# Attention with merged strided copies of q and k, and row sums of two groups inverted together

**Trace summary.** The page is one execution under the profiler, slowest core; times in us unless marked ns, Lnnn a source line. Parts: engine busy times, 40 slices in busy tenths (PEclk is TensorE's granted clock), DMA queues, the critical chain, the costliest instruction groups (busy, mean ns, idle before and its releaser), DMA issues.

```text
span 593.1 us, 10093 instructions
## 1 busy us (share of the span) xinstructions
PE 573.8 (97%) x3171; PEld 455.4 (77%) x3172; DVE 315.4 (53%) x743; ACT 227.2 (38%) x709; POOL 153.7 (26%) x170
## 2 busy tenths in 40 slices
PE   5999999999999999999999999999999999999995
PEld 4777777777888788888888878888888888545884
DVE  5999999876666665666566641473613003012110
ACT  3788888743333333443434333203203203210011
POOL 5666666641100021223422210100300300311002
PEclk9999999999999999999999999999999999999999
DMA  9667777400000062000000000000392200460001
GB/s 180 156 163 173 174 175 186 98 21 19 18 18 19 18 238 99 19 18 19 34 18 18 18 19 19 32 1 1 141 402 94 86 0 1 161 236 26 0 1 67
DMA packets 68876, 47.21 MB, mean 80 GB/s; under 512 B 54744, under 2 KB 56760, under 8 KB 68848
## 3 DMA queue, kind: packets, MB, share of 16 engines
q1 hardware_dynamic: 64560, 40.49, 23.6%
q0 software_dynamic: 1920, 5.77, 2.7%
q10 hardware_dynamic: 2368, 0.59, 0.6%
HBM read 37.40 MB, written 9.96 MB: 80 GB/s over the span
## 4 chain that ended last, share of the span: by engine, by line
PE 91%; DVE 5%; DMA 2%; issue 1%; POOL 0%; ACT 0%; ACTq 0%; POOLq 0%; DVEq 0%
PE bank L601 17%; PE pair L601 16%; PE pair L1108 14%; PE bank L1121 7%; PE pair L1121 6%; PE pair L734 5%; PE pair L762 3%; PE pair L1178 3%; PE pair L718 3%; PE bank L1778 2%; PE pair L1756 2%; PE pair L732 2%; PE bank L745 2%; PE pair L1003 2%; PE bank L1017 2%; PE bank L1198 1%
## 5 line engine op out<-in xcount | busy, mean ns | idle before, releaser
L1651 POOL TENSOR_TENSOR rstd<-ln_small 128x1 f32 (+1 forms) x18 | 25.4, 1410 | 169.2 <-DVE ln_small L669 169.2
L1074 POOL DMA_INDIRECT out<-work,lead_sidx x18 | 18.9, 1049 | 189.8 <-ACT work L1067 155.2
L601 PE MATMUL pair<-w_hi,x_hi 128*128 128x512 f32 x144 | 58.6, 407 | 0.1
L601 PE MATMUL pair<-w_hi,x_lo 128*128 128x512 f32 x144 | 56.4, 392 | 0.0
L601 PE MATMUL bank<-w_hi,lnT_hi 128*128 128x512 f32 x144 | 56.3, 391 | 0.0
L601 PE MATMUL pair<-w_lo,x_hi 128*128 128x512 f32 x144 | 56.1, 390 | 0.0
L601 PE MATMUL bank<-w_lo,lnT_hi 128*128 128x512 f32 x144 | 56.0, 389 | 0.0
L601 PE MATMUL bank<-w_hi,lnT_lo 128*128 128x512 f32 x144 | 56.0, 389 | 0.0
L1056 DVE SCALAR_TENSOR_TENSOR lead_h<-pair,lead_h 128x512 fp32r<-128x512 f32 x18 | 12.5, 692 | 73.3 <-ACT lead_h L1052 73.3
L1108 PE MATMUL pair<-big_x,lead_hi 128*128 128x512 f32 x128 | 50.2, 392 | 0.1
L1108 PE MATMUL pair<-big_x,lead_lo 128*128 128x512 f32 x128 | 49.8, 389 | 0.0
(11 more groups left out here) (275 smaller groups left out, 1273.4 us busy)
## 6 DMA issues: line engine op xcount, KB each, us to landing
entry<-in_moe_w SPq DMA_DIRECT2D x12, 1024.0 KB, 8.5
arena<-in_q SPq DMA_DIRECT2D x32, 144.0 KB, 2.9
x_dram<-work SPq DMA_DIRECT2D x18, 256.0 KB, 2.0
arena<-in_moe_w SPq DMA_DIRECT2D x8, 512.0 KB, 7.4
arena<-in_k SPq DMA_DIRECT2D x28, 144.0 KB, 3.1
arena<-in_v SPq DMA_DIRECT2D x16, 144.0 KB, 2.3
work<-in_v SPq DMA_DIRECT2D x16, 135.0 KB
arena<-in_moe_w_in SPq DMA_DIRECT2D x8, 256.0 KB, 3.3
```

Source lines behind the costliest of these rows:

```text
L601: ins = pe.matmul(ps[:, cols], a, b, start=first and n == 1, stop=last and n == 3 * len(lhs))
L1074: pool.indirect_dma_start(out=out, out_offset=bass.IndirectOffsetOnAxis(ap=lead_sidx[:, tile:tile + 1], axis=0), in_=lead_y[tile % 2], in_ ...
L1651: pool.tensor_tensor(rstd[:, bass.ds(t, 1)], var_eps, minus_half, ALU.pow).then_inc(rstd_ready, 1)
```

**Starting point.**

| what | value |
|---|---|
| time, median of 3 runs | 594.94 us (594.88 to 595.42) |
| the profiled execution | 594.89 us |
| its span | 593.1 us |
| TensorE busy | 573.8 us (97%) |
| VectorE busy | 315.4 us (53%) |
| ScalarE busy | 227.2 us (38%) |
| GpSimd busy | 153.7 us (26%) |

**Computes.**

```python
# q, k, v: 4 x 8 heads x 576 tokens x 64, float32
scores = scale * np.matmul(q, k.transpose(0, 1, 3, 2))
rel = pos[:, None] - pos[None, :]
mask_local = (rel >= 0) & (rel < 32)                               # heads 0-3
mask_strided = (rel >= 0) & (pos[None, :] % 32 == pos[:, None] % 32)  # heads 4-7
scores = np.where(masks, scores, -1e9)
scores = scores - np.max(scores, axis=-1, keepdims=True)
attn = np.exp(scores)
attn = attn / (np.sum(attn, axis=-1, keepdims=True) + 1e-09)
out = np.matmul(attn, v)
# then: x @ w_in, softmax-weighted unit, layer norm, @ w_out, then top-1 experts
```

**Modification.** For strided heads the two copies per piece of q or k become one, which reads 35 columns for every 32: the source pattern overlaps, and the three surplus columns fill places that no matmul reads. The surplus columns after the last token are set to zero once. The row sums and inverses get a place for each of the six groups, in one array, and one add and one reciprocal, at the odd group, serve that group and the even one before it. GpSimd waits accordingly.

```diff
--- before.py
+++ after.py
@@ -41,6 +41,7 @@
     GROUPS = [(True, [0, 1]), (True, [2, 3]), (True, [4, 5]), (False, [0, 1]), (False, [2, 3]), (False, [4])]
     NG = len(GROUPS)
     PART = 2 * JR
+    OVER = RMAX * ST - STRIDE
     assert JT // 2 * PART == S and PART % STRIDE == 0
     NI = B * H // 4
     SCALE = D ** -0.5
@@ -102,9 +103,6 @@
         g_row = sb("g_row", FF)
         wg = sb("wg", KC * STRIDE)
         neg_max = [sb(f"neg_max{b}", 4) for b in range(2)]
-        row_stats = sb("row_stats", 6 * 4)
-        row_sum = [row_stats[:, b * 4:(b + 1) * 4] for b in range(3)]
-        row_inv = [row_stats[:, b * 4:(b + 1) * 4] for b in range(3, 6)]
 
 
         at = [0]
@@ -119,6 +117,9 @@
         q_raw = [q_raw_all[:, i * 2 * JT * D:(i + 1) * 2 * JT * D] for i in (0, 1)]
         k_raw = [q_raw_all[:, i * 2 * JT * D:(i + 1) * 2 * JT * D] for i in (2, 3)]
         v_loc = take(2 * JT * D)
+        row_stats = take(2 * NG * 4)
+        row_sum = [row_stats[:, g * 4:(g + 1) * 4] for g in range(NG)]
+        row_inv = [row_stats[:, (NG + g) * 4:(NG + g + 1) * 4] for g in range(NG)]
         v_str = work[:, 2 * FF:2 * FF + 2 * ST * D]
         q_T = [take(S), take(ST * SR)]
         k_T = [take(2 * (S + STRIDE)), take(2 * ST * SR)]
@@ -240,6 +241,7 @@
         consts = sem("consts")
         mask_ready = sem("mask_ready")
         zeroed = sem("zeroed")
+        over_zeroed = sem("over_zeroed")
         in_turned = sem("in_turned")
         q_out = sem("q_out")
         k_out = sem("k_out")
@@ -362,9 +364,9 @@
             if kind == 0:
                 return [(cols[:, m * PART:(m + 1) * PART], ps[:, 0:PART])]
             full = cols.rearrange("p (t s a) -> p a s t", t=ST, s=RMAX)[:, m * PART // STRIDE:(m + 1) * PART // STRIDE]
-            turned = ps[:, 0:PART].rearrange("p (a r) -> p a r", r=STRIDE)
-            return [(full[:, :, 0:RMIN, :], turned[:, :, 0:RMIN * ST].rearrange("p a (s t) -> p a s t", t=ST)),
-                    (full[:, :, RMIN, 0:STRIDE - RMIN * ST], turned[:, :, RMIN * ST:STRIDE])]
+            one = ps[:, 0:1]
+            return [(full, bass.AP(tensor=one.tensor, offset=one.offset,
+                                   ap=[one.ap[0], [STRIDE, PART // STRIDE], [ST, RMAX], [1, ST]]))]
 
         def v_tile(local, t, hh):
             rows = P if local else NA * RES[t]
@@ -562,8 +564,8 @@
                 rows, keys = rows_keys(g)
                 n = 2 * len(tiles)
                 block = probs[g % 3][0:rows, 0:n * keys].rearrange("p (n c) -> p n c", n=n)
-                pool.wait_ge(inverted, NG * i + g + 1)
-                pool.tensor_tensor(block, block, row_inv[g % 3][0:rows, 0:n].unsqueeze(2).to_broadcast([rows, n, keys]),
+                pool.wait_ge(inverted, NG // 2 * i + g // 2 + 1)
+                pool.tensor_tensor(block, block, row_inv[g][0:rows, 0:n].unsqueeze(2).to_broadcast([rows, n, keys]),
                                    ALU.mult).then_inc(normed, 1)
 
             def round_w(i, m):
@@ -779,6 +781,7 @@
                         up_tile(pe, t, half, range(c, c + 1))
 
             pe.wait_ge(consts, 2)
+            pe.wait_ge(over_zeroed, 1)
             for n in range(4):
                 turn_third(*third(n))
             steps(pe, step, True)
@@ -801,7 +804,7 @@
                     cols = slice(n * keys, (n + 1) * keys)
                     ins = act.activation(probs[g % 3][0:rows, cols], score_ps[g % 2][0:rows, cols], ACT.Exp,
                                          bias=neg_max[g % 2][0:rows, n:n + 1],
-                                         accum_out=row_sum[g % 3][0:rows, n:n + 1])
+                                         accum_out=row_sum[g][0:rows, n:n + 1])
                 ins.then_inc(exped, 1)
 
             def take_o(i, g):
@@ -837,6 +840,7 @@
 
             for kind in range(2):
                 load_heads(act, k, k_raw[kind], 0, kind)
+            act.wait_ge(zeroed, 1)
             for n in range(4):
                 take_q(*third(n))
             steps(act, step, True)
@@ -844,6 +848,10 @@
 
         def attention_dve(dve):
 
+            for ps in qk_ps[0]:
+                ins = dve.memset(ps[:, PART:PART + OVER], 0.0)
+            ins.then_inc(over_zeroed, 1)
+            dve.memset(row_stats[:, :], 1.0)
             dve.memset(v_loc[0:STRIDE, :], 0.0)
             dve.memset(wg[:, :], 0.0)
             dve.memset(k_T[0], 0.0)
@@ -870,15 +878,18 @@
                                   AX.X, ALU.max, negate=True).then_inc(maxed, 1)
 
             def invert(i, g):
-                local, tiles = GROUPS[g]
-                rows, _ = rows_keys(g)
-                n = 2 * len(tiles)
-                c = NG * i + g
-                dve.wait_ge(exped, c + 1)
-                dve.tensor_scalar(row_sum[g % 3][0:rows, 0:n], row_sum[g % 3][0:rows, 0:n], EPS_SUM, None,
-                                  ALU.add).then_inc(dve_link, 1)
-                dve.wait_ge(dve_link, c + 1)
-                dve.reciprocal(row_inv[g % 3][0:rows, 0:n], row_sum[g % 3][0:rows, 0:n]).then_inc(inverted, 1)
+
+                if g % 2 == 0:
+                    return
+                both = (g - 1, g)
+                rows = max(rows_keys(b)[0] for b in both)
+                n = 4 + 2 * len(GROUPS[g][1])
+                pair = NG // 2 * i + g // 2
+                sums, invs = (row_stats[0:rows, (first + g - 1) * 4:][:, 0:n] for first in (0, NG))
+                dve.wait_ge(exped, NG * i + g + 1)
+                dve.tensor_scalar(sums, sums, EPS_SUM, None, ALU.add).then_inc(dve_link, 1)
+                dve.wait_ge(dve_link, pair + 1)
+                dve.reciprocal(invs, sums).then_inc(inverted, 1)
 
             def take_p(i, g):
                 local, tiles = GROUPS[g]
```

**Estimate beforehand.** TensorE was taken to set the attention stage's time, with VectorE almost as full. Over 8 steps, 2 to 3.5 us lost and 1 to 1.9 us won back, net about +1.2 us: 596.1 us, range 592.6 to 600.5.

**Effect.** The edit hardly moved the run time (+0.35%).

The changed kernel took 596.41 us (median of 14 runs, 595.64 to 599.16) against 594.90 us (594.08 to 595.42, 14 runs) for the kernel before. The ratio is 1.0035, 95% interval 1.0026 to 1.0044: slower by about 0.35%.

What follows compares the result with a forecast made beforehand.

Steps and rivals of the forecast that it cites:

- main cause: In attention, the even group's inverse comes one group later while TensorE turns its probabilities at the same place: 2 to 3.5 us lost.
- both sides of the sum: Over 8 attention steps: 2 to 3.5 us lost to stalls, against 1 to 1.9 us won back from gaps and start.
- The size of the stall: Third local group, inverted after strided group 4's scores: needs 2.1 us in a 1.86 us window, stalling 0.25 to 0.4 us per step.
- The other two even groups: Even groups besides the third local one: windows of about 2.25 and 2.45 us, so they stall little or not at all.
- gaps and the start: TensorE's idle gaps in attention, some 1.5 us over the stage, plus perhaps 0.4 us of the start: 1 to 1.9 us back.
- the small copies: Second copies of the strided k on VectorE, 172 ns each: they go, with nearly all of what goes off the path.
- the start: Start of the attention stage, where copies of k are on the chain: perhaps 0.4 us to be saved.
- VectorE's savings: In attention, what VectorE saves can give back no more than TensorE's gaps, some 1.5 us, plus perhaps 0.4 us of the start.
- strongest way to a faster kernel: Lighter VectorE starts its maxima so promptly that no stall appears and most gaps close: about 593.2 us; chance of faster 0.30.

**Why the prediction was right.**

The time forecast was 596.1 us, within 592.6 to 600.5; 596.41 us was measured, against 594.90 us before. The main cause that was forecast acted, and in the repeating steps both sides of the sum came out. But about half of the loss or more had another cause, which was not in the sum, and a saving in the last step, not in it either, made up for part of that. That the total came so near is partly luck.

**Main cause.** The paired inverse comes one group later for the even group, while TensorE transposes that group's probabilities where it always did. The chain of row maximum, add, reciprocal and normalisation no longer fits between two groups' scores. Moving the inverse ahead of the row maxima, with nothing else changed, took the kernel from 596.41 to 594.31 us, just under the 594.90 us before (ratio 0.9990, interval 0.9980 to 0.9999), and the six middle steps of the attention from 84.80 to 82.89 us (83.87 before). Delaying the inverse by a memset of 0.27 us brought it to 599.88 us.

**The size of the stall.** Forecast was 0.25 to 0.4 us per step ahead of the third local group, from a need of 2.1 us (from the end of group 4's scores until the third local group can be transposed) in a window of 1.86 us (until TensorE is done with group 5's scores). In the trace the need was 2.13 us (scores of group 4 done at 49.29, transposes begun at 51.42) in a window of 1.74 us, and TensorE was idle for 0.39 us. Some of that had been idle before: the time from the start of group 5's scores to the start of the next group's, in which these transposes lie, grew by 0.17 us per step (2.18 to 2.35). The other two even groups were to stall little or not at all: the same time around the transposes of the first local group, from group 3's scores to group 4's, grew by 0.17 us as well (2.21 to 2.38), the one for group 4 by nothing. Together that is 0.34 us per step, 2.0 us over six steps and, at the same rate, 2.7 us over eight, where 2 to 3.5 us was forecast.

**What came back.** Forecast was 1 to 1.9 us from gaps and the start. The six steps became 0.93 us longer, not 2.0, so 1.1 us came back in them, most of it between the scores of groups 4 and 5 (2.34 to 2.20 us per step). At the same rate that is 1.5 us over eight steps. The net of eight steps would be +1.2 us, which is the forecast. In addition the last step, from its first mask matmul to its last, took 16.84 us before and 16.41 us after the change (with the wait for v described below out of the way), and that 0.4 us wasn't in the sum.

**Why VectorE was relieved by more than the removed instructions.** In the kernel before, an add of row sums of 96x4 took 321 ns in the mean, and about 155 ns in 13 of 21 cases. From 15 to 105 us, 19 adds of all shapes took over 170 ns, up to 923, and each of them ended 22 to 27 ns after an operation of GpSimd on a weight. One of them:

```profile
46.73 1.27 POOL L580 TENSOR_TENSOR w_lo<-arena,w_hi  x1
47.45 0.58 DVE L878 TENSOR_SCALAR row_stats<-row_stats 96x4 f32<-96x4 f32 x1
```

The paired adds of 96x8 took 156 ns, and they stand where GpSimd mostly waits for them. The Trainium skill, SBUF — State Buffer (section "Who interferes with whom"), says that such an operation of VectorE can need a pair of ports that it shares with GpSimd, and that whichever of the two comes second is held up for the whole of the other's instruction. The trace agrees with these 19 adds. Over the six steps VectorE's busy time fell from 80.33 to 76.00 us.

**The merged copies.** The prediction counted the small copies, 172 ns each, as removed work, mostly off the path, and put 0.4 us on the start. That was wrong. The merged copy reads 210 columns in 531 ns, and the two copies it replaces overlapped so well that four took 1.01 us where two merged ones take 1.07 us. Merged copies alone, without the pairing, made the kernel slower, 595.96 us. Together with the pairing they cost the steps nothing: with the pairing alone the six steps are the same 84.80 us.

**VectorE's part.** The prediction took TensorE as the limit and VectorE as almost full. Its statement that VectorE's savings are worth only the gaps held. But VectorE was a second limit: memsets that made it busy for 0.68 us more per step, in the kernel before, made the step 0.57 us longer and the kernel 4.3 us slower (598.92 us).

**What was missed.** The pairing also delays GpSimd's rounding of a weight, which SyncE's queue waits for: 2.3 us in the trace of the change, not at all before. In the last step but one this pushed four constants' loads and the strided v behind them so late that TensorE waited for v: 0.2 us in the trace of the change, 0.8 us with the pairing alone, 1.6 us with the inverse first. The constants loaded behind v, the changed kernel took 595.52 us with no run above 596.01, where single runs had gone up to 599.16. In the kernel before the same move did nothing (594.77 us). So of the 1.5 us (by the medians) to 2.1 us (by the ratio) that the change cost, 0.7 to 1.4 us was this queue, and near 0.7 us is left for the longer steps less the shorter last one.

**The other side.** The prediction's strongest way to a faster kernel was 593.2 us, if no stall appeared and most gaps closed. With the inverse first and the constants behind v, the idle time ahead of the third local group shrank to about 0.24 us per step, a step took 13.81 us against 13.98 before, and the kernel took 593.53 us (ratio 0.9974, interval 0.9964 to 0.9984), with the copies in two pieces 593.09 us.

**What to carry to other kernels.**

When small operations of two stages are batched, the earlier one waits for the later. Take the time from the last input to the first use, with every handover, and compare it with the distance in the engine that sets the pace. Then put the batched operation first in its engine's order, as soon as its inputs are there. Ask also what else was released by the operation that moved: here a queue of loads, released by a third engine behind the moved operation, caused half of the loss or more.

**What the runs showed of the hardware.**

Two copies out of PSUM behind one another on VectorE overlap: 180 columns of 477 ns and 12 of 172 ns, twice, took 1.01 us and not 1.30. Summed busy times overstate what dropping the second one saves.

A tiny add on VectorE (96x4, 155 ns by itself) that ran while GpSimd split or rounded a weight lasted until 22 to 27 ns after GpSimd's operation ended, up to 923 ns. The wait stands in the add's own duration, not as idle time.

A memset of 128x256 took 272 ns on VectorE, and a tiny add right behind it 103 ns where it otherwise took 156.

The steps repeat to a few hundredths: variants with the same limiting chain had the same 84.80 or 82.87 us over six steps in traces of different executions. The part before the second step varied by up to 0.8 us between traces, from 23.66 to 24.44 us for the change and its form with the constants later, whose code is the same there. A single trace's span can't settle a few tenths of a microsecond; the step's length can.
